# An attention and two-MLP kernel on one core: main loop in chunks of 512 tokens and a last one of 192, in place of chunks of 480

### Which function is being tuned?

```python
# x [1, 12480, 128], inducing [32, 128]
def mab(q, kv):
    s = scale * (q @ kv.transpose(0, 2, 1))
    s = s - s.max(-1, keepdims=True)
    a = np.exp(s)
    a /= a.sum(-1, keepdims=True) + 1e-09
    return a @ kv
h = mab(I, x)                      # I: the inducing points
x = mab(x, h)                      # [12480, 128]
hid = x @ w_in                     # first MLP: 128 -> 2048 -> 128
x = np.maximum(0.01 * hid, hid) @ w_out
hid = x @ w_in2                    # second MLP: 128 -> 2048 -> 128
x = (hid * (1.0 / (1.0 + np.exp(-1.702 * hid)))) @ w_out2
```

### Which lines change?

The first phase keeps its blocks of 120 tokens per quarter (now called BLOCK1, 26 of them). The main loop takes 128 tokens per quarter, so 24 chunks of 512 tokens and a 25th of 4 x 48 = 192. Each matmul, activation and copy of the main loop is 512 elements wide, and 192 for the last chunk. The host's layout of the output keeps its 26 blocks of 120, so that a chunk's store is cut where a block of the output ends: two DMAs for each chunk of 512 and one for the last. The loop of the stores is written out, and five iterations in place of four are written out at the end of the main loop.

```diff
-    CHUNKS, _, TOK = out_chunks.shape
-    N = CHUNKS * TOK
-    BLOCK = TOK // QUARTERS
+    BLOCKS1, _, _ = out_chunks.shape
+    N = x_transposed.shape[1]
     QTOK = N // QUARTERS
+    BLOCK1 = x_blocks.shape[0]
+    BLOCK = 128
+    TOK = QUARTERS * BLOCK
+    CHUNKS = -(-QTOK // BLOCK)
+    LAST_BLOCK = QTOK - (CHUNKS - 1) * BLOCK
...
+        def block_rows(chunk):
+            return LAST_BLOCK if at(chunk, CHUNKS - 1) else BLOCK
+        def chunk_tokens(chunk):
+            return QUARTERS * block_rows(chunk)
+        def stores(chunk):
+            first, end = chunk * BLOCK, chunk * BLOCK + block_rows(chunk)
+            cuts = [first] + [b for b in range(0, QTOK, BLOCK1) if first < b < end] + [end]
+            return list(zip(cuts, cuts[1:]))
...
+        LOOPED = (CHUNKS - 2 - PEELED) // 2 * 2
-            with eng.Fori(PEELED, CHUNKS - 2, 2) as i:
+            with eng.Fori(PEELED, PEELED + LOOPED, 2) as i:
...
-            with sp.Fori(0, CHUNKS - 1, 2) as t:
-                for half in range(2):
-                    sp.wait_ge(out_copied, t + (half + 1))
-                    sp.dma_start(out_chunks[bass.ds(t + half, 1), :, :].rearrange("t c n -> (t c) n"),
-                                 out_sb[:, half, :]).then_inc(out_stored[half], 16)
+            for t in range(CHUNKS):
+                sp.wait_ge(out_copied, t + 1)
+                held = out_sb[:, t % 2, 0:chunk_tokens(t)].rearrange("c (q r) -> c q r", q=QUARTERS)
+                for first, end in stores(t):
+                    b = first // BLOCK1
+                    block_out = out_chunks[b, :, :].rearrange("c (q r) -> c q r", q=QUARTERS)
+                    sp.dma_start(block_out[:, :, first - b * BLOCK1:end - b * BLOCK1],
+                                 held[:, :, first - t * BLOCK:end - t * BLOCK]).then_inc(out_stored[t % 2], 16)
...
-                        nc.tensor.matmul(ps[:, h1_bank(i, p), 0:TOK], w_tile(g_stack, p), a_stack[:, half, :],
+                        n = chunk_tokens(i)
+                        nc.tensor.matmul(ps[:, h1_bank(i, p), 0:n], w_tile(g_stack, p), a_stack[:, half, 0:n],
                                          start=True, stop=True).then_inc(h1_ready, 1)
...
-                        nc.scalar.activation(gelu[:, f % DEPTH, :], h2, ACT.Gelu_apprx_sigmoid)
-                        nc.scalar.activation(gelu_hi[:, f % DEPTH, :], h2, ACT.Gelu_apprx_sigmoid).then_inc(gelu_ready, 1)
+                        n = chunk_tokens(t)
+                        h2 = ps[:, h2_bank(t, f), 0:n]
+                        nc.scalar.activation(gelu[:, f % DEPTH, 0:n], h2, ACT.Gelu_apprx_sigmoid)
+                        nc.scalar.activation(gelu_hi[:, f % DEPTH, 0:n], h2, ACT.Gelu_apprx_sigmoid).then_inc(gelu_ready, 1)
...
-                            dve.wait_ge(out_stored[half], (i - half) * 8 - 16)
+                            dve.wait_ge(out_stored[half], (i - half) * 16 - 32)
```

More of the change, by code:

```diff
@@ L51, in attention_moe_kernel @@
     EPS = 1e-9
-    GROUPS1 = [(b, min(b + 4, CHUNKS)) for b in range(0, CHUNKS, 4)]
-    GROUPS2 = [(0, 1), (1, 4)] + GROUPS1[1:]
+    GROUPS1 = [(b, min(b + 4, BLOCKS1)) for b in range(0, BLOCKS1, 4)]
+    GROUPS2 = [(0, 1), (1, 4)] + [(b, min(b + 4, CHUNKS)) for b in range(4, CHUNKS, 4)]
     X_T_LOADED = (4,)
@@ L59, in attention_moe_kernel @@
     BY_QUARTERS = (0, 1)
-    assert QTOK == CHUNKS * BLOCK and M * QUARTERS == 128 and C == 128
+    assert QTOK == BLOCKS1 * BLOCK1 and M * QUARTERS == 128 and C == 128 and 0 < LAST_BLOCK <= BLOCK1
     LAG_OUT1, LAG_IN2, LAG_OUT2 = 3, 5, 8
@@ L83, in attention_moe_kernel @@
         d_hi = sb("d_hi", [128, C], fp32)
-        probs = sb("probs", [BLOCK, CHUNKS * 128], fp32)
+        probs = sb("probs", [BLOCK, BLOCKS1 * 128], fp32)
         scores_t = sb("scores_t", [128, QTOK], fp32)
@@ L115, in attention_moe_kernel @@
         x_t = sb("x_t", [128, N], fp32, early)
-        x_blk = sb("x_blk", [BLOCK, CHUNKS * QUARTERS * C], fp32, early)
+        x_blk = sb("x_blk", [BLOCK1, BLOCKS1 * QUARTERS * C], fp32, early)
         early.close()
@@ L195, in tokens, with tokens2, n_tokens2 @@
         def tokens(group):
-            return slice(group[0] * BLOCK, group[1] * BLOCK)
+            return slice(group[0] * BLOCK1, group[1] * BLOCK1)
         def n_tokens(group):
-            return (group[1] - group[0]) * BLOCK
+            return (group[1] - group[0]) * BLOCK1
+        def tokens2(group):
+            return slice(group[0] * BLOCK, min(group[1] * BLOCK, QTOK))
+        def n_tokens2(group):
+            return min(group[1] * BLOCK, QTOK) - group[0] * BLOCK
+        def block_rows(chunk):
[6 more added lines that the diff above has]
+            return list(zip(cuts, cuts[1:]))
         def prob_cols(group):
@@ L272, in run_iterations @@
                 iteration(i, i % 2)
-            with eng.Fori(PEELED, CHUNKS - 2, 2) as i:
+            with eng.Fori(PEELED, PEELED + LOOPED, 2) as i:
                 iteration(i, 0)
                 iteration(i + 1, 1)
-            for i in range(CHUNKS - 2, CHUNKS + 2):
+            for i in range(PEELED + LOOPED, CHUNKS + 2):
                 iteration(i, i % 2)
@@ L299, in _ @@
             sp.dma_start(w_out2_sb[:, :], w_out2).then_inc(w_out2_loaded, 16)
-            with sp.Fori(0, CHUNKS - 1, 2) as t:
-                for half in range(2):
-                    sp.wait_ge(out_copied, t + (half + 1))
-                    sp.dma_start(out_chunks[bass.ds(t + half, 1), :, :].rearrange("t c n -> (t c) n"),
-                                 out_sb[:, half, :]).then_inc(out_stored[half], 16)
+            for t in range(CHUNKS):
[6 more added lines that the diff above has]
+                                 held[:, :, first - t * BLOCK:end - t * BLOCK]).then_inc(out_stored[t % 2], 16)
             for half in range(2):
-                sp.wait_ge(out_stored[half], 16 * (CHUNKS // 2))
+                sp.wait_ge(out_stored[half], 16 * sum(len(stores(t)) for t in range(half, CHUNKS, 2)))
         @block.gpsimd
@@ L372, in turn_x @@
                         col = (b * QUARTERS + q) * C
-                        last = nc.tensor.transpose(ps[:, q, (b - first) * BLOCK:(b - first + 1) * BLOCK],
-                                                   x_blk[:, col:col + C], ident[0:BLOCK, 0:BLOCK])
+                        last = nc.tensor.transpose(ps[:, q, (b - first) * BLOCK1:(b - first + 1) * BLOCK1],
+                                                   x_blk[:, col:col + C], ident[0:BLOCK1, 0:BLOCK1])
                     last.then_inc(x_turned, 1)
@@ L392, in turn_p1 @@
                 for b in range(first, end):
-                    last = nc.tensor.transpose(ps[0:BLOCK, P1_BANK, (b - first) * 128:(b - first + 1) * 128],
-                                               scores_t[:, b * BLOCK:(b + 1) * BLOCK], ident[:, :])
+                    last = nc.tensor.transpose(ps[0:BLOCK1, P1_BANK, (b - first) * 128:(b - first + 1) * 128],
+                                               scores_t[:, b * BLOCK1:(b + 1) * BLOCK1], ident[:, :])
                 last.then_inc(p1_turned, 1)
@@ L459, in s2 @@
                 for q in range(QUARTERS):
-                    last = nc.tensor.matmul(ps[q * M:(q + 1) * M, S2_BANK[g], 0:n_tokens(GROUPS2[g])], h_t[:, q * M:(q + 1) * M],
-                                            x_t_q[:, q, tokens(GROUPS2[g])], start=True, stop=True)
+                    last = nc.tensor.matmul(ps[q * M:(q + 1) * M, S2_BANK[g], 0:n_tokens2(GROUPS2[g])], h_t[:, q * M:(q + 1) * M],
+                                            x_t_q[:, q, tokens2(GROUPS2[g])], start=True, stop=True)
                 last.then_inc(s2_ready, 1)
@@ L467, in turn_s2 @@
                 for b in range(first, end):
-                    last = nc.tensor.transpose(ps[0:BLOCK, S2_BANK[g], (b - first) * 128:(b - first + 1) * 128],
-                                               scores_t[:, b * BLOCK:(b + 1) * BLOCK], ident[:, :])
+                    rows = block_rows(b)
+                    last = nc.tensor.transpose(ps[0:rows, S2_BANK[g], (b - first) * 128:(b - first + 1) * 128],
+                                               scores_t[:, b * BLOCK:b * BLOCK + rows], ident[:, :])
                 last.then_inc(s2_turned, 1)
@@ L499, in turn_pack @@
                     pe.wait_ge(shifted, 4)
+                rows = block_rows(t)
                 for q in range(QUARTERS):
-                    last = nc.tensor.transpose(ps[:, Y_BANK[half], q * BLOCK:(q + 1) * BLOCK],
-                                               pack[:, q, :, :].rearrange("p s m -> p (s m)"), ident[0:BLOCK, 0:BLOCK])
+                    last = nc.tensor.transpose(ps[:, Y_BANK[half], q * rows:(q + 1) * rows],
+                                               pack[0:rows, q, :, :].rearrange("p s m -> p (s m)"), ident[0:rows, 0:rows])
                 last.then_inc(stack_turned, 1)
@@ L522, in iteration @@
                             pe.wait_ge(y_copied, t - 1)
```

(72 more changed lines are left out.)

20 lines of the change are left out of this document (12 added, 8 removed).

### Where does the old version spend its time?

The page is one execution under the profiler, slowest core; times in us unless marked ns, Lnnn a source line. Parts: engine busy times, 40 slices in busy tenths (PEclk is TensorE's granted clock), DMA queues, the critical chain, the costliest instruction groups (busy, mean ns, idle before and its releaser), DMA issues.

```text
span 1002.5 us, 14453 instructions
## 1 busy us (share of the span) xinstructions
PE 980.8 (98%) x4817; PEld 828.6 (83%) x4817; DVE 627.5 (63%) x1179; ACT 679.5 (68%) x1364; POOL 30.6 (3%) x42
## 2 busy tenths in 40 slices
PE   6798999999999999999999999999999999999998
PEld 4556888888888888888888888888888888888887
DVE  2278666666666666656666666666666666566654
ACT  2356776776776676676767767767766766767666
POOL 0092000000000000000000000000000000000000
PEclk9799999999999999999999999999999999999999
DMA  9900000000000000000000000000000000000000
GB/s 200 305 3 1 1 11 11 1 10 11 0 10 10 10 0 10 10 0 10 10 10 0 10 10 0 10 10 0 10 10 10 0 10 10 0 10 10 11 1 20
DMA packets 9794, 19.34 MB, mean 19 GB/s; under 512 B 851, under 2 KB 8531, under 8 KB 8651
## 3 DMA queue, kind: packets, MB, share of 16 engines
q1 hardware_dynamic: 9771, 19.02, 6.5%
HBM read 12.63 MB, written 6.39 MB: 19 GB/s over the span
## 4 chain that ended last, share of the span: by engine, by line
PE 93%; DMA 3%; DVE 2%; SPq 1%; issue 0%; ACT 0%; DVEq 0%
PE ps L591 9%; PE ps L571 9%; PE ps L592 9%; PE ps L570 9%; PE ps L593 9%; PE ps L569 9%; PE ps L523 9%; PE ps L525 9%; PE ps L524 9%; PE ps L540 9%; DMA x_blk<-x_blocks 3%; PE ps L501 1%; DVE relu_lo L794 1%; PE ps L529 1%; SPq L288 1%; PE ps L404 0%
## 5 line engine op out<-in xcount | busy, mean ns | idle before, releaser
L822 DVE TENSOR_TENSOR gelu_lo<-gelu,gelu_hi 128x480 fp32r<-128x480 f32 x416 | 273.8, 658 | 315.5 <-ACT gelu_hi L684 313.2
L683 ACT ACTIVATE gelu<-ps 128x480 f32<-128x480 f32 x416 | 237.8, 572 | 263.9 <-PE ps L593 263.8
L794 DVE SCALAR_TENSOR_TENSOR relu_lo<-ps,relu_hi 128x480 fp32r<-128x480 f32 x416 | 270.8, 652 | 9.4 <-ACT relu_hi L666 9.3
L666 ACT ACTIVATE relu_hi<-ps 128x480 fp32r<-128x480 f32 x416 | 241.1, 580 | 8.6 <-PE ps L540 7.4
L684 ACT ACTIVATE gelu_hi<-ps 128x480 fp32r<-128x480 f32 x416 | 235.3, 566 | 0.0
L523 PE MATMUL ps<-relu_lo,w_out_hi 128*128 128x480 f32 x416 | 161.7, 389 | 3.0 <-DVE relu_lo L794 3.0
L525 PE MATMUL ps<-relu_hi,w_out_hi 128*128 128x480 f32 x416 | 158.5, 381 | 0.0
L524 PE MATMUL ps<-relu_hi,w_out_lo 128*128 128x480 f32 x416 | 158.2, 380 | 0.0
L591 PE MATMUL ps<-y_lo,w_in_hi 128*128 128x480 f32 x416 | 158.2, 380 | 0.0
L540 PE MATMUL ps<-a_stack,g_stack 128*128 128x480 f32 x416 | 158.0, 380 | 0.0
L570 PE MATMUL ps<-gelu_hi,w_out_lo 128*128 128x480 f32 x416 | 157.7, 379 | 0.0
(11 more groups left out here) (95 smaller groups left out, 589.2 us busy)
## 6 DMA issues: line engine op xcount, KB each, us to landing
out_chunks<-out_sb SPq DMA_DIRECT2D x26, 240.0 KB, 2.0
x_blk<-x_blocks SPq DMA_DIRECT2D x4, 960.0 KB, 16.8
w_out_sb<-w_out SPq DMA_DIRECT2D x2, 1024.0 KB, 29.7
w_in_sb<-w_in SPq DMA_DIRECT2D x2, 1024.0 KB, 31.6
x_blk<-x_blocks SPq DMA_DIRECT2D x8, 240.0 KB, 5.9
w_in_blk<-w_in_blocks SPq DMA_DIRECT2D x1, 1024.0 KB, 33.4
x_t<-x_transposed SPq DMA_DIRECT2D x1, 960.0 KB, 24.5
x_blk<-x_blocks SPq DMA_DIRECT2D x1, 480.0 KB, 29.6
```

Source lines behind the costliest of these rows:

```text
L794: nc.vector.scalar_tensor_tensor(out=relu_lo[:, p % DEPTH, :], in0=ps[:, h1_bank(i, p), 0:TOK], scalar=0.0, in1=relu_hi[:, p % DEPTH, :].b ...
L822: nc.vector.tensor_tensor(gelu_lo[:, f % DEPTH, :], gelu[:, f % DEPTH, :], gelu_hi[:, f % DEPTH, :].bitcast(fp32), ALU.subtract).then_inc( ...
```

### How long did it take before?

| | before |
|---|---|
| time, median of 3 runs | 1003.98 us (1001.75 to 1004.94) |
| span of the profiled execution | 1002.5 us |
| TensorE (PE) busy | 980.8 us, 98% |
| TensorE weight load (PEld) busy | 828.6 us, 83% |
| ScalarE (ACT) busy | 679.5 us, 68% |
| VectorE (DVE) busy | 627.5 us, 63% |
| GpSimd (POOL) busy | 30.6 us, 3% |
| chain that ended last | PE 93%, DMA 3%, DVE 2%, SyncE queue 1% |
| granted TensorE clock from 90 to 980 us | 1.00 |
| stores of the result | 26 of 240.0 KB, 2.0 us from issue to landing |

### What did the forecast say?

The prediction took TensorE to bound the main loop and summed 1003.98 - 3.0 (fewer matmuls) - 0.3 (transposes) + 0.5 (weight loads) + 1.2 (ScalarE) - 0.4 (end) = 1002.0 us, range 998.0 to 1006.5.

### Faster or slower?

The kernel now needs 0.67% less time.

The changed kernel took 997.1 us (median of 4 runs, 996.13 to 998.68) against 1003.15 us for the kernel before (4 runs). The ratio is 0.9933, with a 95% interval of 0.9919 to 0.9947, so it is faster by 0.5 to 0.8%. The forecast was 1002.0 us with a range of 998.0 to 1006.5.

What follows compares the result with a forecast made beforehand.

Steps and rivals of the forecast that it cites:

- TensorE bounds the loop, so its pace per token sets the time.: Main loop: TensorE never idles from 90 to 980 us, matmuls following at 219 ns each.
- 18.5 ns a matmul are not columns. I take them as fixed for each matmul and its weights.: Main-loop matmuls: of 219 ns, 480 columns take 200 ns; about 18.5 ns were taken as fixed whatever the width.
- the prediction's own rival: Main-loop matmuls: the 18.5 ns grow with the columns, the -3.0 us vanish, about 1005 us; no chance given.
- 160 x 18.5 ns = -3.0 us: Main loop: chunks fall from 26 to 25, so 160 of 4160 matmuls go, each saving 18.5 ns.
- The last chunk costs 0.5 us for weight loads and 1.2 us for ScalarE.: 192-column chunk: matmuls of 98.5 ns, +0.5 us allowed for weights; ScalarE sets 0.68 us for some 13 tiles, +1.2 us.
- The strongest way to slower: Last chunk: 192-column matmuls stay at 219 ns, adding 19 us, about 1021 us; that or worse had chance 0.12.
- The other rival: Main loop: a floor on matmuls with new weights keeps 512 columns at about 219 ns, tens of us faster; chance 0.07.
- Stores in two pieces hide behind a chunk.: Main-loop stores: all but the last hide behind a chunk of about 37 us, adding no time.
- 0.4 us less was forecast: Kernel's end: the last copy and the waits shrink, net of a store in shorter runs, -0.4 us.

### Why the prediction missed

**The main cause.** The kernel is faster because its ring buffers (`gelu`, `y`, `relu` and their parts) came to lie elsewhere: within each of the two groups that are allocated in a row, they now start whole multiples of 2048 bytes apart. Wider and fewer matmuls bring little or nothing. With a gap of 64 bytes ahead of eight of the changed kernel's buffers and all else kept it took 1003.6 us, 1.0001 of the kernel before; as changed it took 997.1 us, 0.9933. In the steady loop that is 37.71 against 37.41 us for each chunk of 512 tokens. With the old width of 480 columns and the buffers in slots of 512 elements the kernel took 998.5 us (0.9945), against 1003.4 us in slots of 480, so the wider chunks add some 1.4 us (998.5 against 997.1; the 95% intervals of the two ratios overlap, and with the gaps they add nothing). TensorE, which never waits there, ran 1 to 2 ns a matmul faster.

**TensorE bounds the loop, so its pace per token sets the time.** Right. The pace went from 73.96 to 73.07 ns a token, and that with the narrow chunk explains 7.3 of the 7.5 us between the two spans.

**"18.5 ns a matmul are not columns. I take them as fixed for each matmul and its weights."** This is the step that failed: the sum carries the excess of a 480-column matmul over to 512 columns and has no term for where the buffers lie. By it, 32 more columns add 161 x 13.3 ns to the 35.50 us of an iteration of the loop, so 37.65 us for 512 tokens. Measured were 37.41 us, and 24 x 0.24 us = 5.8 us is about the whole miss (4.9 us). With the 64-byte gaps the same iteration takes 37.71 us, close to what the sum asks for (an excess that grows with the columns would give 35.50 x 512 / 480 = 37.87): what it missed is the placement.

Nor is the excess a constant. With different widths side by side in one kernel the distance was 118 ns at 256 columns, 187 at 416, 217 at 480 and 232 at 512: only about 5 ns are fixed, the rest grows with the columns. That alone would have made the change slower than forecast, about 1005 us, as the prediction's own rival has it; the kernels with gaps (1003.6 us) and with longer slots of 528 elements (1005.2 us) came out near that. The measured gain has another source: the same 512 columns took 227 or 231 ns on gelu and y as the buffers lay. Before the change nearly all ten distances were equal, and I read an even number as a constant of the engine, when it held for one placement only. The change moved the ring buffers by making their slots longer, which the diff shows only through the value of `TOK`.

**"160 x 18.5 ns = -3.0 us" for fewer matmuls.** Not supported, and that the forecast leaned to faster, as the kernel came out, is luck: it leaned so by this term. With the fixed part of 5 ns it is under 1 us. With chunks of 416 tokens, 30 of them, the kernel took 1008.5 us in one run where a fixed 18 ns asks for some 1016, though there too the buffers lay differently. The gain of the wide chunks with the 64-byte gaps, 12,288 x (73.96 - 73.66) = 3.7 us, is no proof of it either, since it too mixes width and placement: with slots of 528 elements the same sum is 12,288 x (73.96 - 73.80) = 2.0 us.

**The last chunk costs 0.5 us for weight loads and 1.2 us for ScalarE.** Right in size by luck, wrong in its cause. A matmul of 192 columns takes 111 ns, not 98.5, so 160 x 12.5 = 2.0 us against 1.7 us forecast. Alone, a tile takes 0.67 us (0.68 forecast), but that is six matmuls of 111 ns: the two gelu passes, 0.33 us each, overlap, and ScalarE is idle for 0.12 us in each tile. The prediction held that loading weights hardly binds, since it read the four transposes before as 0.33 / 4 = 83 ns each. The 0.33 us go to the start of the next matmul, which follows closer. Narrower windows of the timeline before show the first and the second transpose:

```profile
925.00 0.27 PE L501 MATMUL ps<-ident,pack 120*128 120x120 f32 x1
...
925.10 0.47 PE L501 MATMUL ps<-ident,pack 120*128 120x120 f32 x3
```

They start 0.10 us apart, 103 ns on average in this kernel, for 120 columns that are 50 ns at 2.4 GHz. The Trainium skill (TensorE: Matmul & The Clock Gate, LDWEIGHTS) gives the time of a weight load in ns as the number of its columns over 1.2, so an estimate of 128 / 1.2 = 107 ns here. The distances of 103 and 111 ns lie around it, while the profile books a load of 128x128 weights at 0.19 us, overlapping the next; no run here changed the weight load, so that it sets the 111 ns is not shown.

**"The strongest way to slower": narrow matmuls don't shorten, about 1021 us.** Ruled out by the 111 ns. The other rival, a floor of 219 ns for any matmul with new weights, fell by the same number and by the 227 to 236 ns at 512 columns.

**Stores in two pieces hide behind a chunk.** Right. With chunks of 480 in the new code and two stores each the kernel took 1003.4 us (0.9989), and an iteration 35.50 us, as before. From the start of TensorE's last matmul to the end took 3.8 us before and 3.4 us after, where 0.4 us less was forecast.

**What stays open** is why the offset matters. That other buffers count was shown: moving only relu_hi, relu_lo and a_stack, with longer slots, slowed the matmuls on gelu and y from 227.5 to 230.0 ns (1002.0 us in all). Which of the engines' concurrent reads and writes meet, at which distance they start to, and whether 2048 bytes or another power of two is the unit, wasn't tried; nor whether it is the ring buffers' offset to one another or to the weights, as the gaps changed both. One size of gap was tried.

### What carries over to other kernels?

When a change alters the size of a buffer, it alters the addresses of all that follow; in this loop, bound by TensorE, that alone moved the time by 0.5 to 0.8%, more than the width it was made for (998.5 against 997.1 us). Before crediting such a gain to the algorithm, run it once with a few unused bytes between the buffers, and once with the old work in the new placement. And an excess per instruction read at one width is not a constant: it needs a second width before it enters a sum.

### What did the runs show of the hardware?

- The offset between buffers changes the pace of matmuls that wait for nothing. At 512 columns: 37.41 us an iteration with starts whole multiples of 2048 bytes apart within each group of buffers, 37.71 us with gaps of 64 bytes between them, 37.79 us with slots of 528 elements. TensorE was busy in every microsecond and its granted clock 1.00 (2.4 GHz) from 200 to 800 us in all of these.
- Matmuls of 192 columns with new weights each follow one another at 111 ns, 31 ns over their columns; those of 256 columns at 118 ns, 11 ns over them. Transposes of 120 columns follow at 103 ns, 53 ns over theirs.
- The 49 stores, in short packets (26,307 under 512 bytes in the kernel, 851 before), landed in 2.4 us (median, 4.6 at most) against 2.0 us for whole rows, and cost nothing behind a chunk of 37 us.
